# Combining most expert outputs during the last eight expert tiles, and adding those eight tiles to the output indirectly

**Profile.** The page is one execution under the profiler, slowest core; times in us unless marked ns, Lnnn a source line. Parts: engine busy times, 40 slices in busy tenths (PEclk is TensorE's granted clock), DMA queues, the critical chain, the costliest instruction groups (busy, mean ns, idle before and its releaser), DMA issues.

```text
span 1284.6 us, 21248 instructions
## 1 busy us (share of the span) xinstructions
PE 1190.4 (93%) x6591; PEld 1042.2 (81%) x6592; DVE 502.8 (39%) x1069; ACT 450.4 (35%) x821; POOL 475.4 (37%) x477
## 2 busy tenths in 40 slices
PE   5999999999999999999996299999999999999970
PEld 5999999889999999998985278888888888888860
DVE  6666666553444443444475421111111111111134
ACT  4555565433434353434431022222222222222210
POOL 6545555480010100101389659099980000001305
PEclk8999999989999999999997599999999999999995
DMA  6554554410010000101232714274511111112518
GB/s 171 147 160 143 146 169 134 134 43 1 1 50 1 18 31 0 49 0 49 81 134 95 261 56 157 84 254 177 180 41 41 41 41 49 41 41 73 155 41 294
DMA packets 80360, 121.49 MB, mean 95 GB/s; under 512 B 29312, under 2 KB 29312, under 8 KB 80320
## 3 DMA queue, kind: packets, MB, share of 16 engines
q1 hardware_dynamic: 59216, 74.05, 18.3%
q10 hardware_dynamic: 15264, 27.79, 6.3%
q0 software_dynamic: 5840, 19.14, 4.4%
HBM read 86.35 MB, written 34.60 MB: 94 GB/s over the span
## 4 chain that ended last, share of the span: by engine, by line
PE 90%; DMA 3%; DVE 2%; POOL 1%; SPq 1%; issue 1%; ACT 1%; ACTq 0%; DVEq 0%; POOLq 0%
PE ps L1018 7%; PE ps L1193 6%; PE ps L1195 6%; PE ps L1194 6%; PE ps L1169 6%; PE ps L1171 6%; PE ps L1170 6%; PE ps L1076 5%; PE ps L1078 5%; PE ps L1077 5%; PE ps L1092 5%; PE ps L1093 5%; PE ps L1091 5%; PE ps L982 3%; PE ps L1179 3%; PE ps L983 2%
## 5 line engine op out<-in xcount | busy, mean ns | idle before, releaser
L434 POOL TENSOR_TENSOR W<-raw,W 128x512 fp32r<-128x512 f32 x160 | 207.9, 1299 | 13.3
L920 DVE TENSOR_TENSOR hT_lo<-ps,hT_hi 128x512 fp32r<-128x512 f32 x82 | 52.8, 686 | 309.0 <-ACT hT_hi L630 309.0
L453 POOL DMA_INDIRECT x_sorted<-x,rows_of x36 | 36.3, 1008 | 291.9 <-DVE rows_of L817 280.3
L432 POOL TENSOR_SCALAR W<-raw 128x512 fp32r<-128x512 f32 x160 | 101.7, 635 | 106.7 <-DMA raw<-w_all 105.3
L1169 PE MATMUL ps<-W,xs_hi 128*128 x328 | 132.9, 405 | 3.3 <-DVE xs_lo L914 3.3
L1076 PE MATMUL ps<-x_hi,W 128*128 128x384 f32 x384 | 132.8, 346 | 2.0 <-DVE g_sb L759 2.0
L1193 PE MATMUL ps<-W,hT_hi 128*128 x328 | 130.3, 397 | 2.3 <-DVE hT_lo L920 2.3
L759 DVE SCALAR_TENSOR_TENSOR g_sb<-ps,h_abs 128x384 f32<-128x384 f32 x96 | 53.5, 557 | 200.2 <-ACT h_abs L572 198.1
L1195 PE MATMUL ps<-W,hT_lo 128*128 x328 | 130.3, 397 | 0.0
L1194 PE MATMUL ps<-W,hT_hi 128*128 x328 | 130.3, 397 | 0.0
L1078 PE MATMUL ps<-x_hi,W 128*128 128x384 f32 x384 | 130.2, 339 | 0.0
(11 more groups left out here) (167 smaller groups left out, 2304.2 us busy)
## 6 DMA issues: line engine op xcount, KB each, us to landing
raw<-w_all SPq DMA_DIRECT2D x80, 512.0 KB, 6.6
xs<-x_sorted ACTq DMA_DIRECT2D x43, 256.0 KB, 2.6
y_packed<-y_sb ACTq DMA_DIRECT2D x41, 256.0 KB, 2.0
q_raw<-qT SPq DMA_DIRECT2D x64, 144.0 KB, 3.0
k_raw<-kT SPq DMA_DIRECT2D x64, 144.0 KB, 3.0
y_packed<-x2T SPq DMA_DIRECT2D x14, 512.0 KB, 3.7
out<-y_high ACTq DMA_DIRECT2D x18, 256.0 KB, 5.0
v_sb<-v SPq DMA_DIRECT2D x32, 128.0 KB, 2.2
```

Source lines behind the costliest of these rows:

```text
L434: pool.tensor_tensor(W[:, buf, 1, at], raw[buf][c // 2][:, c % 2, :], hi.bitcast(FP32), ALU.subtract).then_inc(s_w, 1)
```

**Timings so far.**

| what | us |
|---|---|
| median of the runs | 1287.86 |
| the profiled execution's own time | 1286.34 |
| its span in the profile | 1284.6 |
| TensorE busy | 1190.4 (93%) |
| GpSimd issues the gathers of `y_low` (18, with waits) | from 1179.1 |
| the last tile's eviction begins | 1247.9 |
| first and last issue of a `y_high` gather begin | 1251.6 and 1275.6 |

**Reference program.**

```python
x = attention(q, k, v)                      # 4 x 8 heads, 576 x 64 -> (2304, 512)
x = softplus(x @ w_in) @ w_out              # 512 -> 2048 -> 512
logits = x @ w_gate + log1p(exp(x @ w_noise)) * noise
top2 = argpartition(-logits, 2)[:, :2]      # top2_w: softmax over the two
out = zeros((2304, 512))
for e in range(8):
    for k in range(2):
        mask = top2[:, k] == e
        h = maximum(x[mask] @ w1[e], 0)     # 512 -> 1024
        out[mask] += top2_w[mask, k, None] * (h @ w2[e])
```

**Patch.** The last eight tiles are taken out of the loop and written out one by one ("late" tiles, `bulk` is the number of the others). When the `bulk` tiles are stored, both rows of every token are gathered, in pairs. A row that belongs to a late tile is replaced by one row of zeros. VectorE weights and sums these pairs between its parts of the late tiles, in the numbers of `COMBINE`, and the sums are stored to `out` by SyncE's queue. A late tile is multiplied by its gates as ScalarE evicts it, stored, read back, and added to `out` by an indirect DMA that accumulates; the last of them is added from SBUF without the store. Each add waits for the one before it, and the first for all 18 stores. To know the tokens and gates of a late tile, the rows of `x_sorted` get four more columns with the token's number, a table of gates (token x expert) is written to HBM, and eight small loads and eight small gathers read from them. `out` and `y_packed` get 128 further rows, for the padding and the zeros.

```diff
+LATE = 8
+RING_Y = 12
+BACK = 4
+COMBINE = (0, 2, 4, 5, 4, 3, 0, 0)
...
 # SyncE, behind the scatters
+            for i in range(LATE):
+                row = sp.value_load(table[0:1, ds(bulk + (T_ROW + i), 1)], min_val=0, max_val=NE * CAP)
+                sp.dma_start(late_tok[:, i, :], x_sorted[ds(row, P), DM:XW].bitcast(I32)).then_inc(s_late_tok, 16)
             for u in range(CPW // 2):
                 load_pair(4, u)
...
+            for t in range(NTILE):
+                sp.wait_ge(s_sum, t + 1)
+                sp.dma_start(out[t * P:(t + 1) * P, :], y_high[:, t % RING_Y, :]).then_inc(s_out[t % RING_Y], 16)
+            for i in range(LATE - 1):
+                sp.wait_ge(s_stored, (bulk + i) * 16 + 17)
+                wait(sp, s_add, 16 * (i - BACK + 1))
+                sp.dma_start(y_back[:, i % BACK, :], y_packed[ds((bulk + i) * P, P), :]).then_inc(s_back[i % BACK], 16)
 # GpSimd
+            pool.wait_ge(s_stored, bulk * 16 + 1)
             for t in range(NTILE):
-                if t >= 2:
-                    pool.wait_ge(s_low[t % 2], 16 * (t // 2))
-                pool.indirect_dma_start(y_low[:, t, :], None, y_packed[:, :], ...)
-            pool.wait_ge(s_stored, last * 16 + 17)
-            for t in range(NTILE):
+                slot = t % RING_Y
                 if t >= RING_Y:
-                    pool.wait_ge(s_out[t % RING_Y], 16 * (t // RING_Y))
-                pool.indirect_dma_start(y_high[:, t % RING_Y, :], None, y_packed[:, :], ...)
+                    pool.wait_ge(s_out[slot], 16 * (t // RING_Y))
+                pool.indirect_dma_start(y_low[:, slot, :], None, y_packed[:, :], ...)
+                pool.indirect_dma_start(y_high[:, slot, :], None, y_packed[:, :], ...)
+            for n in range(RING_Y):
+                pool.wait_ge(s_out[n], 16 * len(range(n, NTILE, RING_Y)))
+            for i in range(LATE):
+                if i < LATE - 1:
+                    pool.wait_ge(s_back[i % BACK], 16 * (i // BACK + 1))
+                    y = y_back[:, i % BACK, :]
+                else:
+                    pool.wait_ge(s_y_sb, bulk + (LATE + FIRST))
+                    y = y_sb[:, :]
+                wait(pool, s_add, 16 * i)
+                pool.indirect_dma_start(out[:, :], bass.IndirectOffsetOnAxis(ap=late_tok[:, i, 0:1], axis=0), y, None,
+                                        compute_op=ALU.add).then_inc(s_add, 16)
 # ScalarE, late tiles
+                act.activation(y_sb[:, :], ey_ps[:, :], ACT.Copy, scale=late_gate[:, i:i + 1]).then_inc(s_y_sb, 1)
+                if i < LATE - 1:
+                    act.wait_ge(s_y_sb, t + 2)
+                    act.dma_start(y_packed[ds(t * P, P), :], y_sb[:, :]).then_inc(s_stored, 16)
 # VectorE: three more steps on the gates in each group, then before split_xs(1) four more steps for y_rows,
 # behind it five for the late tiles, and in place of the two loops at the end
+            for i in range(LATE):
+                t = bulk + i
+                split_h(t, 0)
+                split_h(t, 1)
+                if i < LATE - 2:
+                    split_xs(t + 2)
+                for n in range(sum(COMBINE[:i]), sum(COMBINE[:i + 1])):
+                    combine(n)
```

More of the change, by code:

```diff
@@ L56 @@
 YT = MINT + NE
-LOWT = NTILE
-ZERO_T = YT - 2 * (PAIRS - 2)
-assert ZERO_T <= LOWT
+LATE = 8
+ZERO_ROW = YT * P
+ZEROED = YT - MINT + LATE + 1
+XW = DM + 4
 MAXT = 48
-RING_Y = 9
+RING_Y = 12
+BACK = 4
+COMBINE = (0, 2, 4, 5, 4, 3, 0, 0)
+assert sum(COMBINE) == NTILE and len(COMBINE) == LATE
 RING = 3
-T_BUF, T_SET, T_ROW, T_END, T_PAD, T_LAST = 0, MAXT, 2 * MAXT, 3 * MAXT, 3 * MAXT + NE, 3 * MAXT + 2 * NE
-T_LEN = T_LAST + 1
+T_BUF, T_SET, T_ROW, T_END, T_PAD, T_BULK = 0, MAXT, 2 * MAXT, 3 * MAXT, 3 * MAXT + NE, 3 * MAXT + 2 * NE
+T_LEN = T_BULK + 1
 BUFS = 3
@@ L88, in wait, with build @@
     eng.wait_ge(sem, value)
-ROUTE_STEPS = 6 + 13
-def build(nc, qT, kT, v, w_all, w_gate, w_noise, noise, out, x_sorted, y_packed):
+ROUTE_STEPS = 6 + 5 + 11
+def build(nc, qT, kT, v, w_all, w_gate, w_noise, noise, out, x_sorted, y_packed, gate_of):
     ctx = ExitStack()
@@ L118, in build @@
         with ExitStack() as tmp:
-            y_low = sb("y_low", [P, NTILE, DM], FP32, tmp)
+            sb("hold_bufs", [P, 2 * 2 * WCOLS], FP32, tmp)
+            y_low = sb("y_low", [P, RING_Y, DM], FP32, tmp)
             y_high = sb("y_high", [P, RING_Y, DM], FP32, tmp)
+            y_back = sb("y_back", [P, BACK, DM], FP32, tmp)
         with ExitStack() as tmp:
@@ L161, in build @@
             xs_lo = sb("xs_lo", [P, DM], FP32R, tmp)
-        x2 = sb("x2", [P, GT, DM], FP32)
-        x2T = sb("x2T", [P, KD, P], FP32)
-        zeros = x2T
+        x2 = sb("x2", [P, GT, XW], FP32)
+        with ExitStack() as tmp:
+            y_sb = sb("y_sb", [P, DM], FP32, tmp)
+        zeros = sb("zeros", [P, XW], FP32)
+        x2T = zeros[:, 0:DM].rearrange("p (k n) -> p k n", k=KD)
+        tok = sb("tok", [P, NTILE + 1], I32)
+        gate_tab = sb("gate_tab", [P, NTILE + 1, NE], FP32)
+        late_tok = sb("late_tok", [P, LATE, XW - DM], I32)
+        late_at = sb("late_at", [P, LATE], I32)
+        late_gate = sb("late_gate", [P, LATE], FP32)
         r_e = sb("r_e", [P, GT, NE], FP32)
@@ L272, in build @@
         s_stored = sem("s_stored")
-        s_low = [sem(f"s_low{n}") for n in range(2)]
+        s_low = [sem(f"s_low{n}") for n in range(RING_Y)]
         s_high = [sem(f"s_high{n}") for n in range(RING_Y)]
@@ L277, in build @@
         s_yzero = sem("s_yzero")
-        s_xzero = sem("s_xzero")
+        s_ids = sem("s_ids")
+        s_gates = sem("s_gates")
+        s_gate_tab = sem("s_gate_tab")
+        s_late_tok = sem("s_late_tok")
+        s_late_at = sem("s_late_at")
+        s_late_gate = sem("s_late_gate")
+        s_back = [sem(f"s_back{n}") for n in range(BACK)]
+        s_add = sem("s_add")
         s_out = [sem(f"s_out{n}") for n in range(RING_Y)]
@@ L338, in _ @@
                     load_pair(0, h // 4)
[L339 to L343, removed]
+                if h == 3:
+                    sp.dma_start(out[TOK:TOK + P, :], zeros[:, 0:DM]).then_inc(s_yzero, 16)
+                if h < ZEROED:
+                    at = (YT - h) * P
+                    sp.dma_start(y_packed[at:at + P, :], zeros[:, 0:DM]).then_inc(s_yzero, 16)
             sp.wait_ge(s_colT, 3 * HEADS)
@@ L362, in _ @@
             sp.wait_ge(s_scat, 16 * 2 * NTILE)
+            sp.wait_ge(s_pad, 16 * NE)
+            sp.wait_ge(s_table, 3)
+            bulk = sp.value_load(table[0:1, T_BULK:T_BULK + 1], min_val=MINT - LATE, max_val=YT - LATE)
+            for i in range(LATE):
+                row = sp.value_load(table[0:1, ds(bulk + (T_ROW + i), 1)], min_val=0, max_val=NE * CAP)
+                sp.dma_start(late_tok[:, i, :], x_sorted[ds(row, P), DM:XW].bitcast(I32)).then_inc(s_late_tok, 16)
             for u in range(CPW // 2):
                 load_pair(4, u)
-            sp.wait_ge(s_table, 3)
+            sp.wait_ge(s_gates, GROUPS)
+            sp.dma_start(gate_of.rearrange("(t p e) one -> p t (e one)", p=P, e=NE), gate_tab[:, :, :]).then_inc(s_gate_tab, 16)
             for n in range(5, SETS):
@@ L450, in scatter @@
                 pool.wait_ge(s_routed, g + 1)
+                pool.wait_ge(s_ids, g + 1)
                 for j in range(GT):
@@ L477, in _ @@
                     split_chunk(n, c)
+            pool.wait_ge(s_late_at, 1)
+            pool.wait_ge(s_gate_tab, 16)
+            for i in range(LATE):
+                pool.indirect_dma_start(late_gate[:, i:i + 1], None, gate_of[:, :],
+                                        bass.IndirectOffsetOnAxis(ap=late_at[:, i:i + 1], axis=0)).then_inc(s_late_gate, 16)
             pool.wait_ge(s_table, 4)
-            end = pool.value_load(table[0:1, T_END + NE - 2:T_END + NE - 1], min_val=0, max_val=MAXT)
@@ L482, in _ @@
-            pool.wait_ge(s_stored, end * 16 + 1)
+            third = pool.value_load(table[0:1, T_END + 5:T_END + 6], min_val=0, max_val=MAXT)
+            pool.wait_ge(s_ydone, third + FIRST)
             apart(pool)
+            bulk = pool.value_load(table[0:1, T_BULK:T_BULK + 1], min_val=MINT - LATE, max_val=YT - LATE)
+            pool.wait_ge(s_stored, bulk * 16 + 1)
+            apart(pool)
+            pool.wait_ge(s_yzero, 16 * (ZEROED + 1))
             for t in range(NTILE):
-                if t >= 2:
-                    pool.wait_ge(s_low[t % 2], 16 * (t // 2))
-                pool.indirect_dma_start(y_low[:, t, :], None, y_packed[:, :],
-                                        bass.IndirectOffsetOnAxis(ap=y_rows[:, t, 0:1], axis=0))\
-                    .then_inc(s_low[t % 2], 16)
@@ new lines, in _ @@
+                if t >= RING_Y:
+                    pool.wait_ge(s_out[slot], 16 * (t // RING_Y))
+                pool.indirect_dma_start(y_low[:, slot, :], None, y_packed[:, :],
```

(120 more changed lines are left out.)

26 lines of the change are left out of this document (10 added, 16 removed).

**Outcome.** New time over old: 0.9891, so faster.

The kernel after took 1272.72 us (median of 4 runs, 1270.73 to 1273.5), the kernel before 1287.28 us in the same comparison. The ratio is 0.9891 (95% interval 0.9876 to 0.9906): 1.1% faster. The profiled execution took 1270.73 us, with a span of 1268.6 us, 16.0 us less than the span of before.

What follows compares the result with a forecast made beforehand. TensorE was taken to bound the kernel until the last tile, with a tail of about 36 us behind it. 1287.9 - 15.6 (tail) + 1 (marking tokens) gave about 1273; predicted 1272 us, range 1261 to 1285.

Steps and rivals of the forecast that it cites:

- the tail: Stretch without matmuls behind the last tile, about 36 us; moving gathers and sums under late tiles was to give back 15.6 us.
- the turn to the experts: Start of the expert stage: up to 4 us won and an estimated 4 us of longer TensorE wait were to nearly cancel.
- the extra VectorE steps: Before the second tile's split: they were to lengthen TensorE's wait of 1.74 us by an estimated 4 us.
- the chain of adds: At the end: eight dependent adds of 5 us each from 1229 to 1269, setting the end instead of the last tile.
- 4 us won: Start of the expert stage: small loads hold back weight loads sharing DMA engines with the 6.64 us first xs load; up to 4 us.
- marking tokens: A cost of a microsecond more, added to the forecast time.
- No delay from the work under the late tiles: Late tiles: 36 gathers about 1.3 us apart end near 1200, ahead of combining steps, so VectorE should not delay a split.
- The way to end slower: Accumulating DMAs take 7.5 us each, eight end at 1289; with extra steps 1294 us; chance of slower by over 0.3%: 0.08.

**Why the prediction was right in its total and wrong in its parts.**

The total was forecast as 1272 us (its own sum gives 1273) and measured as 1272.72. That is right to the microsecond, and largely by luck: 15.6 us were to come from the tail, and the tail gave less than half of that.

**The main cause.** The gain of 14.6 us comes for the most part from two side effects of the change: the added tiles moved hT_hi and hT_lo, the stationary operand of the `w2` matmuls, to other SBUF addresses, and the small loads of token numbers hold the weight loads of the third expert back behind the first load of xs. The changed kernel with both side effects undone took 1285.79 us against 1286.97 of before, a ratio of 0.9995: without them nothing is left, so the moved gathers and sums just pay for the work that they need. With only the placement of hT_hi and hT_lo undone it took 1278.04 us, so placement is worth about 5 us by the medians (6.5 in the tile stage of the traces, at the same clock); with only the order of the loads undone it took 1282.14 us, so the order is worth about 9 (8.0 at the turn to the experts).

The moved gathers and sums did shorten the tail by 7.1 us (from 36.7 to 29.5, last eviction to the end), but what feeds them costs nearly as much at the turn to the experts: there the kernel with both undone spends 6.6 us more than before. 4.2 us of them are TensorE's longer wait for VectorE (5.89 us instead of 1.74) and 1.7 us the later landing of the last scatter. Behind the longer wait TensorE also restarted at the lower clock: the granted clock was 0.50 (1.2 GHz) from 746 to 749 us, with matmuls 0.43 us apart, where in the kernel before it was 1.00 behind the short wait (741 to 750 us).

The shares depend on the kernel that they are taken in. In the kernel before, the order of loads alone gave 4.7 us and the placement alone 6.1; by that count (an estimate, since both together were not tried there) some 4 us are left for the moved work, as the new order also hides the extra VectorE steps.

**The step that was mis-sized: the tail.** Moving the gathers and sums under the late tiles was forecast to give back 15.6 us, with adds of 5 us each from 1229 on, ending at 1269. It gave back 7.1. Seen from the last eviction, the forecast put the end 21 us behind it, and it came 29.5 us behind. An add took 5.67 us from start to start, 4.9 to land and 0.8 to the next issue, where the forecast had counted 5 for both: over seven steps 4.7 us more than forecast. The first add began 17.4 us ahead of the last eviction, where 18.9 had been forecast, and the last add takes 7.3 us to the end of the span, 2.3 more than its 5, which the sum left out. Some 2 us of the late start lie in the read of the first late tile from HBM, which the forecast had left out: it was issued behind all stores of sums and landed 3.35 us later. That the chain of adds, and not the last tile, sets the end was right: with plain indirect writes in their place a step fell to 3.8 us and the tail to 15.1 us. The absolute end came true only since TensorE had finished 8.9 us sooner than in the trace from which the sum was made.

**The step that was not seen: the pace of the matmuls.** TensorE's stream was taken as unchanged up to the last tile. But the added and wider tiles of the change pushed hT_hi from SBUF byte 218816 to 219808, and the 984 matmuls of `w2` then followed each other every 0.227 us instead of 0.233. That is 0.14 us a tile, about 5.5 of the 6.1 us by which the stretch from the first eviction to the last shrank. Most of the rest is in the last tile but one, 11.78 us instead of 12.24: the loop had transposed a tile beyond the end there, and the written-out tiles don't. The kernel before with its h tiles moved to these addresses, and nothing of the change, took 1280.43 us against 1286.53, with evictions 12.25 us apart instead of 12.39. The profile of before held a sign of it: matmuls of one shape at one clock took 389 to 392 ns in two of the three lines of `w1` and 395 to 396 in all three of `w2`. A list of tile addresses beside the diff would have shown that hT moves.

**The turn to the experts: the gain was right, the loss was not.** Forecast were 4 us won, since the small loads hold back the weights that slow the first load of xs, 4 us lost in the extra VectorE steps, and 1 us for marking tokens. No run shows that last one by itself. The load did land in 2.68 us instead of 6.64. With the weight loads alone held back in the kernel before, it took 1282.28 us against 1286.97, and its turn was 3.8 us shorter. The 4 us loss did not occur, and the same order of loads is why: the weights also came late for GpSimd, whose splits slow VectorE's small steps, so these ran in 0.16 us instead of up to 1.14 and were done before xs needed VectorE. TensorE's wait there stayed at 1.74 us. With the old order and the new steps it was 5.5 to 5.9 us. What was lost instead is 1.7 us in the scatters, now with rows of 516 elements, whose last landed after 7.42 us instead of 5.70, and about 1 us in the third load of xs, which now meets the weights (6.46 us, and TensorE waits 1.65 us for it). Why rows of 516 elements land later is open. The turn gave 1.1 us in all, where no gain was forecast.

**No delay from the work under the late tiles: right.** The 36 gathers were issued about 1.3 us apart, from 1147.06 to 1191.48, and stayed ahead of the combining steps (from 1153 to near 1200 had been forecast), and evictions stayed 12.25 us apart with up to five combining steps between two splits.

**The way to end slower did not come true.** It needed adds of 7.5 us each (called twice a gather, though twice the 3.5 us of a gather is 7.0), and they were 5.67 apart. What came nearest to it is the load order: had the small loads stood behind the weights, and had the tiles stayed in place, the change would have been worth nothing.

**What to carry to other kernels.**

Split a measured gain by stages before crediting it to the idea. Here a right total hid that two side effects made up the difference, and each was had in the kernel before with an edit of one to three lines (to 1282.28 and to 1280.43 us; both together were not tried).

When a diff adds or widens an SBUF tile, compare the addresses of the tiles behind it, and if a matmul's pace changes at the same granted clock, pad them back first. And when matmuls of one shape run at two paces in one profile at the same clock (here 389 and 395 ns), try the place of the slower one's operand.

A chain of dependent indirect adds is priced by its length times issue and landing (here 5.7 us), so it has to begin earlier than its whole length ahead of the end, or be shorter. What its first link waits for, here a read that stood behind 18 stores on its queue, belongs to its price. And hold bulk loads back until the one small load that the next stage waits for has landed.

**What the runs showed of the hardware.**

**The place of a stationary operand changes the pace of matmuls.** At a granted clock of 1.00, fp32r matmuls of 128x512 took 389 to 390 or 395 to 396 ns by the place of their stationary operand (hT). The start of hT_hi was 219808 in the four fast kernels (the changed one, the same with the old order of loads or with adds that only write, and the kernel before with its h tiles moved), and in the slow ones 218816 (twice), 218848, 218912 (twice, once with all tiles moved) and 219840 (twice). What fits all of them: fast where hT and W stand alike within 256 bytes (both 160 past a multiple), slow elsewhere (192, 224, 192 and 32 past, with W at 160; 32 with W at 0). The `w1` matmuls, whose xs_hi stood like W in every run, kept the fast pace. This rule is read off the addresses and was not tested with another address that it calls fast; only that the address decides is shown. It also leaves a small thing unexplained: evictions were 12.39 us apart with 218816 and 218912, and 12.41 with 218848 and 219840. The Trainium skill, "TensorE: Matmul & The Clock Gate", section "Step-by-step: what each phase is for", says that loading the next weights takes no SBUF read bandwidth from the running matmul. Here matmul and load of weights do overlap, yet the pace depends on where the stationary operand stands, by 6 ns a matmul. What in the chip does it is open.

**Small VectorE steps slow down beside GpSimd.** A two-input step on 128x3 elements took 1.14 us while GpSimd split weights in SBUF, and 0.17 us while it was quiet; a reciprocal took 0.18 us in both. The Trainium skill, "SBUF — State Buffer", section "Who interferes with whom", says that a VectorE instruction with two SBUF inputs contends with a GpSimd instruction that reads SBUF, and one with a single input doesn't outside the faster modes. The trace agrees on that two-input step and the reciprocal. A one-input step on 128x3 elements took 0.94 us beside GpSimd and 0.16 without; that fits only if it ran in a faster mode, which no trace shows.

**An accumulating indirect DMA** of 128 rows of 2 KB took 4.9 us from issue to landing, and one that only writes took 2.7 to 3.8 (five of seven 2.7 to 2.8). The Trainium skill, "DMA: Bandwidth & Descriptors", section "Rules for kernel authors", says that an accumulate reads its destination and writes it later, with nothing held in between, and that the earlier DMA's semaphore has to be waited for. The first part fits the extra 1.9 us, of which 0.6 are GpSimd's own instruction (1.56 us instead of 0.97), but no run shows where the rest goes. That wait is what makes the adds a chain here, and leaving it out was not tried.
